# Loads of an attention phase in another order, and 24 dummy products behind the first score products

## The chip, the cores and the metric

The program runs on one core of a Trainium2 chip. The metric is the device time of one execution in microseconds (us); lower is better. Engines: TensorE (PE, with PEld for its weight loads), VectorE (DVE), ScalarE (ACT), GpSimd (POOL) and SyncE (SP), which here issues transfers.

## What is computed

Three stages follow one another: a linear attention with decay per channel, a mixture of eight experts with a sequential routing rule, and a normalised two-layer network with a residual. The first is the one that the change touches:

```
B, H, S, D = 2, 8, 768, 48
for t in range(S):
    kt, vt, rt = (k[:, :, t], v[:, :, t], r[:, :, t])
    cur = np.einsum('bhd,bhe->bhde', u[None] * kt, vt)
    y[:, :, t] = np.einsum('bhd,bhde->bhe', rt, state + cur)
    state = w[None, :, :, None] * state + np.einsum('bhd,bhe->bhde', kt, vt)
...
e = fresh_e if s == 0 or local_gate[b, s] < 0.5 else prev_e   # argmax of x @ w_gate, or the token before's
out[b, s] = p[e] * (np.maximum(x[b, s] @ w1[e], 0) @ w2[e])
...
out = x + np.maximum(norm(x) * g_ln @ w_ch1, 0) @ w_ch2
```

## The kernel before, in words

All engines run lists of instructions written out by hand, each in its own order, and meet at semaphores. The attention takes the 768 positions of the two batch entries as NT = 12 blocks of 128 rows, alternating between the two; b is the block's batch entry. For a block i there are four loads, all issued by SP on one queue: `tin` (r and k turned, so that the head dimension lies on the partitions, 512 KB), `kr` (k and r as rows, 384 KB), `vn` (v as rows, 192 KB); and once `ub` (the bonus u, broadcast to all 128 partitions, 192 KB), `wcol` (the decays), `wg` and `gcol` (small weights for later). `tin` and `kr` have three buffers each (RING), `vn` four (VRING), so a load for block i waits on semaphores until what used block i-3 (or i-4) has been consumed.

The work on a block i:

- POOL (L529 to L556): rk = r*k by rows (L535, needs `kr`), then rT of block i+1 = turned r times decay powers (L525, needs `tin`), then ks of block i (L544, needs `kr`), then the decayed state of block i-2 (L552). Before its loop it makes rT of block 0.
- DVE (L831 to L872): X of block i-2 (L836: y turned back plus the diagonal part), the masked scores sc of block i (L846, two halves), the state sum of block i-2 (L853), kT of block i+1 (L825, needs `tin`), then rku = rk times ub (L863) and its sums dg (L865).
- PE (L1119 to L1185), iteration i: score products of block i (L1128: 8 calls, 16 records in the trace), transposes of X of block i-2 (L1135), state products and value products of block i-1 (L1147, L1153), logits of block i-2 (L1166), the addition to the state (L1177), turning y of block i-1 back (L1184).
- ACT: diagonal times v in two halves (L609), copies out of PSUM (L620, L629, L632), and in iterations 2, 4, 6 and 8 the issue of half an expert's weights (L342, L344, 1536 KB each) on its own queue. In the last iterations ACT, DVE and POOL also split the first expert's weights into two parts (L359, L364).

At the start PE runs WARM_UP = 56 products of a zeroed 128x128 bf16 tile with itself (L1111), while DVE makes the tables of decay powers `wp` and `wn`. From iteration 10 on, the routing is worked out for the first eight blocks; POOL then scatters the rows of all blocks to their experts (L518), first eight, later four. The experts and the last network follow; they fill 110 to 416 us of the span.

The order of SP's loads before is a loop: for each i, `tin` i, `kr` i, then `vn` i-1 (L406 to L416).

Of the kernel before, what the change touches and what calls it, by code (L numbers as in the profile page):

```python
# [28 lines left out]
P = 128  # L29
# [5 lines left out]
def program(nc, rkT, rows_kr, rows_v, w, u, w_small, wexp, wch, gain_in, out, xsort, ysort, dims):  # L35
    B, H, S, Dh, E, F, F2 = dims
    D = H * Dh
    CH = S // P
    NT = B * CH
# [10 lines left out]
    WT = 2  # L50
    MT = WT * P
    WARM_UP = 56
    XR = (NT - GT) // WT
    FU = 512 // MT
    NU = KF // FU
# [10 lines left out]
    with ctx:  # L66
# [6 lines left out]
        bank = [ctx.enter_context(nc.psum_tensor(f"bank{i}", [P, 512], F32)) for i in range(8)]  # L73
# [8 lines left out]
        blank = sb("blank", [P, P], BF16)  # L82
# [72 lines left out]
        h2T, _ = at("raw", 0, "h2T", [P, KF2, 2, GT * P], F32R)  # L155
# [12 lines left out]
        ub, _ = at("rows", 9216, "ub", [P, H * Dh])  # L168
# [10 lines left out]
        rku, _ = at("rows", 11264, "rku", [P, H * Dh])  # L179
# [8 lines left out]
        le, _ = at("rows", 0, "le", [P, NT, E])  # L188
        sel, _ = at("rows", 1024, "sel", [P, NT, E])
        pe_, _ = at("rows", 2048, "pexp", [P, NT, E])  # L190
        keep, _ = at("rows", 3072, "keep", [B, S])
        er, _ = at("rows", 7168, "er", [B, S], BF16)
# [28 lines left out]
        s_u_in = sem("bonus_in")  # L221
# [157 lines left out]
        @block.sync  # L379
        def _(sp):  # L380
            def load_t(i):
                q = i % RING

                need(sp, s_rT, i - RING + 1)
                need(sp, s_kT, i - RING + 1)
                sp.dma_start(tin[q][:], rkT[i]).then_inc(s_t[q], 16)

            def load_kr(i):
                q = i % RING

                need(sp, s_rk, i - RING + 1)
                need(sp, s_ks, min(i - RING + 1, NT - B))
                sp.dma_start(kr[q][:], rows_kr[i]).then_inc(s_kr[q], 16)

            def load_v(i):
                q = i % VRING

                need(sp, s_yp, i - VRING + 1)
                need(sp, s_u, i - VRING + 1)
                need(sp, s_dvp, i - VRING + 1)  # L400
                sp.dma_start(vn[q][:], rows_v[i]).then_inc(s_v[q], 16)

            sp.wait_ge(s_pad, 1)
            for hh in range(2):
                sp.dma_start(wcol[hh * HALF:hh * HALF + Dh, :], w[hh]).then_inc(s_w_in, 16)
            for i in range(NT + 1):  # L406
                if i < NT:
                    load_t(i)
                    load_kr(i)
                if i == 0:  # L410
                    sp.dma_start(ub[:], u.broadcast_to([P, D])).then_inc(s_u_in, 16)
                if i > 0:
                    load_v(i - 1)
                if i == 2:
                    sp.dma_start(wg[:], w_small).then_inc(s_small, 16)
                    sp.dma_start(gcol[:], gain_in).then_inc(s_small, 16)  # L416
            split_done(sp, 0)
            load_weights(sp, 2)

            def fill_tail(e):  # L420

                end = sp.value_load(meta[0:1, M_ENDS + e:M_ENDS + e + 1], min_val=e * CAP, max_val=e * CAP + TOK)
                sp.dma_start(xsort[bass.ds(end, MT), :].rearrange("(h p) d -> p h d", p=P),
                             zeros[:].unsqueeze(1).broadcast_to([P, WT, ROW])).then_inc(s_fill, 16)

            sp.wait_ge(s_late, 1)
            sp.wait_ge(s_ends, 1)
            fill_tail(0)

            sp.wait_ge(s_fill, 16)  # L430
            sp.wait_ge(s_scat, 16 * NT)

            sp.dma_start(xrow[:], xsort[0:MT, 0:D].rearrange("(h p) d -> p h d", p=P)).then_inc(m_first, 16)
            sp.wait_ge(s_meta, 1)

            sp.sem_inc(m_in, 16)

            def load_rows(n, start):

                sp.wait_ge(m_in, (n + 1) * 16)  # L440

                sp.wait_ge(m_y, n + 1)
                sp.dma_start(X[:, bass.ds(ring_place(n), WT), :],
                             xsort[bass.ds(start, MT), :].rearrange("(h p) d -> p h d", p=P)).then_inc(m_in, 16)

            for e in range(E):
                tiles = sp.value_load(meta[0:1, M_TILES + e:M_TILES + e + 1], min_val=1, max_val=NT)
                before = sp.value_load(meta[0:1, M_BEFORE + e:M_BEFORE + e + 1], min_val=0, max_val=NT + E)
                with sp.Fori(0, tiles) as i:
                    load_rows(before + i, nc.s_assert_within(  # L450
                        i * MT + e * CAP, e * CAP, e * CAP + TOK,
                        skip_runtime_bounds_check_because="an expert's tiles begin before its rows end"))
                if e + 1 < E:
                    fill_tail(e + 1)
                    sp.wait_ge(s_fill, 16 * (e + 2))
            groups = [sp.value_load(meta[0:1, M_GROUP + g:M_GROUP + g + 1], min_val=1, max_val=NT + E)
                      for g in range(NG)]
            for g in range(NG):
                if g * GT <= ring0 < (g + 1) * GT:

                    sp.wait_ge(f_rd, 1)

                sp.wait_ge(m_free, groups[g] + 2)
                sp.dma_start(X[:, g * GT:(g + 1) * GT, :],
                             ysort[g * GT * P:(g + 1) * GT * P, :].rearrange("(j p) d -> p j d", p=P)).then_inc(f_in[g], 16)
# [612 lines left out]
        def _(pe):  # L1078
# [40 lines left out]
            for i in range(NT + 2):  # L1119
                if i < NT:  # L1120
                    b = i % B
                    pe.wait_ge(s_rT, i + 1)
                    pe.wait_ge(s_kT, i + 1)
                    need(pe, s_sc, 2 * i)
                    for n in range(NP):
                        for h in range(2):
                            q = slice(h * HALF, (h + 1) * HALF)
                            last = pe.matmul(bank[2 + h][:, n * P:(n + 1) * P], kT[b][q, n, :], rT[i % 3][q, n, :],  # L1128
                                             start=True, stop=True)
                    last.then_inc(s_scp, 1)  # L1130
                if i >= 2:
                    pe.wait_ge(s_x, i - 1)
                    need(pe, s_lg, i - 2)
                    for q in range(KD):
                        last = pe.transpose(bank[7][:, q * P:(q + 1) * P], X[:, i - 2, q * P:(q + 1) * P], ident[:])  # L1135
                    last.then_inc(s_xt, 1)
# [3 lines left out]
                if 0 <= j < NT:  # L1140
# [10 lines left out]
                    for n in range(NP):  # L1151
                        for h in range(2):
                            last = pe.matmul(bank[0][halves[h], n * P:(n + 1) * P], vn[j % VRING][:, 2 * n + h, :], sc[b][:, h, n, :],  # L1153
                                             start=False, stop=(n == NP - 1))
# [6 lines left out]
                if i >= 2:  # L1161
# [3 lines left out]
                    for q in range(KD):  # L1165
                        last = pe.matmul(bank[7][:, D:D + E + 1], xTa[:, q * P:(q + 1) * P], wg[:, q, :],  # L1166
                                         start=(q == 0), stop=(q == KD - 1))
                    last.then_inc(s_lp, 1)
                if 0 <= j < NT - B:
# [4 lines left out]
                    for n in range(NP):  # L1174
                        for h in range(2):
                            q = slice(h * HALF, (h + 1) * HALF)
                            last = pe.matmul(bank[5][q, n * Dh:(n + 1) * Dh], ks[b][:, n, q], vn[j % VRING][:, 2 * n + h, :],  # L1177
                                             start=True, stop=True)
# [15 lines left out]
            tiles, before, _, behind, more = expert_regs(pe)  # L1194
# [151 lines left out]
```

## Time and profile before

| what | value |
|---|---|
| runs | 416.61, 416.61, 418.36 us; median 416.61 |
| the profiled execution | 418.34 us |
| its span, first to last instruction | 416.7 us |
| mean granted clock of PE | 0.943 |
| busy share PE, DVE, ACT, POOL | 90%, 52%, 35%, 33% |
| attention, until the scores of block 9 | 58.5 us of the span |

All starts and stretches below are us from the start of the span. The granted clock is given as a share of full speed. A row of a timeline gives start, duration (of the whole run of instructions where it says x16), engine, line, operation and tiles, and in brackets how long the engine had been idle and what released it.

### The profile page before, as it was taken

The page shows a single profiled execution, that of the slowest core. Times are in us where ns is not written, and L with a number is a line of the kernel's source. Part 1 is how long each engine was busy: PE and PEld are TensorE (multiplying, and loading weights), DVE is VectorE, ACT ScalarE, POOL GpSimd, SP SyncE. Part 2 cuts the span into 40 slices and gives each one's busy share as a digit, 9 for nine tenths or more (in the row PEclk, how much of TensorE's full clock was granted, in tenths as well). Part 3 has the DMA queues.
Part 4 walks back from the last instruction along what each step waited for, and adds up shares of the span by engine and source line. Part 5 has one row for each costly group of instructions (what it writes and reads, how often), then busy time and mean ns, then how long its engine had stood idle before and what let it go on. Part 6 is the DMA issues. An engine that isn't in the chain of part 4 may idle for free.

```text
span 416.7 us, 7567 instructions
## 1 busy us (share of the span) xinstructions
PE 375.9 (90%) x2768; PEld 347.8 (83%) x2768; DVE 218.6 (52%) x412; ACT 146.6 (35%) x295; POOL 138.4 (33%) x134
## 2 busy tenths in 40 slices
PE   6799998660299999999999998999999999999993
PEld 5688886550299999999999997889998899988993
DVE  5687779846036647366482798675213651133110
ACT  0355676520053725438264471632002220023000
POOL 5989777384050532605235040400110000100010
PEclk9699999855589999999999999999999999999998
DMA  6989980049446774948627340600110001100000
GB/s 204 327 324 400 371 295 2 0 161 386 140 152 205 294 283 149 375 160 328 252 90 265 106 164 2 191 0 2 38 39 0 1 2 38 39 0 2 19 24 35
DMA packets 17018, 61.07 MB, mean 147 GB/s; under 512 B 2128, under 2 KB 9808, under 8 KB 14672
## 3 DMA queue, kind: packets, MB, share of 16 engines
q1 hardware_dynamic: 12240, 25.87, 17.8%
q10 hardware_dynamic: 2304, 26.74, 17.4%
q0 software_dynamic: 2432, 7.92, 5.0%
q8 instruction: 24, 0.39, 0.4%
q14 instruction: 18, 0.15, 0.1%
HBM read 49.42 MB, written 11.10 MB: 145 GB/s over the span
## 4 chain that ended last, share of the span: by engine, by line
PE 79%; DVE 8%; DMA 4%; POOL 4%; issue 3%; ACT 1%; SPq 1%; DVEq 0%; ACTq 0%; POOLq 0%
PE bank L1204 22%; PE bank L1206 22%; PE bank L1205 22%; POOL xsort L518 3%; PE bank L1128 3%; PE bank L1147 2%; PE bank L1153 2%; DMA tin<-in_rkT 2%; PE bank L1199 1%; DVE split L364 1%; PE bank L1166 1%; DMA xsort<-X,cpos 1%; PE bank L1135 1%; PE bank L1184 1%; PE bank L1177 1%
## 5 line engine op out<-in xcount | busy, mean ns | idle before, releaser
L359 ACT CAST split<-raw 128x1024 fp32r<-128x1024 f32 (+1 forms) x60 | 59.2, 1005 | 0.0
L1204 PE MATMUL bank<-xT,split 128*128 128x256 f32 x192 | 55.2, 288 | 2.1 <-DVE xT L910 2.1
L599 POOL DMA_INDIRECT out<-orow,cpos x12 | 11.6, 970 | 132.7 <-DVE orow L1039 132.7
L1205 PE MATMUL bank<-xT,split 128*128 128x256 f32 x192 | 55.0, 286 | 0.0
L1206 PE MATMUL bank<-xT,split 128*128 128x256 f32 x192 | 55.0, 286 | 0.0
L364 DVE TENSOR_TENSOR split<-raw,split 128x1024 fp32r<-128x1024 f32 (+1 forms) x40 | 51.2, 1294 | 1.9 <-ACT split L359 1.7
L1204 PE MATMUL bank<-split,h2T 128*128 128x384 f32 x144 | 48.7, 338 | 0.0
L1206 PE MATMUL bank<-split,h2T 128*128 128x384 f32 x144 | 48.2, 335 | 0.0
L1205 PE MATMUL bank<-split,h2T 128*128 128x384 f32 x144 | 48.2, 335 | 0.0
L364 POOL TENSOR_TENSOR split<-raw,split 128x1024 fp32r<-128x1024 f32 (+1 forms) x20 | 45.7, 2304 | 6.3 <-ACT split L359 6.2
L718 ACT ACTIVATE h2T<-bank 128x512 fp32r<-128x512 f32 x36 | 21.5, 598 | 72.8 <-PE bank L1206 71.7
L1051 DVE SCALAR_TENSOR_TENSOR h2T<-bank,h2T 128x512 fp32r<-128x512 f32 x36 | 24.9, 691 | 37.5 <-ACT h2T L718 37.4
L1204 PE MATMUL bank<-split,hT 128*128 128x384 f32 x128 | 43.7, 341 | 0.0
L1204 PE MATMUL bank<-split 128*128 128x512 f32 x108 | 42.1, 390 | 1.2 <-DVE split L942 1.2
L1206 PE MATMUL bank<-split,hT 128*128 128x384 f32 x128 | 42.8, 335 | 0.0
L676 ACT ACTIVATE hT<-bank 128x512 fp32r<-128x512 f32 x32 | 19.1, 597 | 67.4 <-PE bank L1206 67.4
L1205 PE MATMUL bank<-split,hT 128*128 128x384 f32 x128 | 42.8, 334 | 0.0
L1206 PE MATMUL bank<-split 128*128 128x512 f32 x108 | 42.1, 389 | 0.0
L1205 PE MATMUL bank<-split 128*128 128x512 f32 x108 | 42.1, 389 | 0.0
L958 DVE SCALAR_TENSOR_TENSOR hT<-bank,hT 128x512 fp32r<-128x512 f32 x32 | 22.0, 687 | 36.6 <-ACT hT L676 36.6
L1204 PEld LDWEIGHTS bank<-xT,split 128*128 128x128 f32 x192 | 37.6, 196 | 2.5 <-DVE xT L910 2.5
L1205 PEld LDWEIGHTS bank<-xT,split 128*128 128x128 f32 x192 | 37.6, 196 | 0.0
(161 smaller groups left out, 698.9 us busy)
## 6 DMA issues: line engine op xcount, KB each, us to landing
raw<-in_wexp ACTq DMA_DIRECT2D x14, 1536.0 KB, 9.4
tin<-in_rkT SPq DMA_DIRECT2D x12, 512.0 KB, 7.7
kr<-in_rows_kr SPq DMA_DIRECT2D x12, 384.0 KB, 6.2
raw<-in_wch ACTq DMA_DIRECT2D x2, 2304.0 KB, 9.6
xsort<-zeros SPq DMA_DIRECT2D x8, 388.0 KB, 5.3
X<-xsort SPq DMA_DIRECT2D x8, 388.0 KB, 5.9
ysort<-yrow POOLq DMA_DIRECT2D x8, 388.0 KB, 7.3
raw<-in_wexp SPq DMA_DIRECT2D x2, 1536.0 KB, 9.5
```

What stands on the lines that cost most here:

```text
L359: act.copy(hi, src).then_inc(s_hi, 1)
L364: eng.tensor_tensor(lo, src, hi.bitcast(F32), ALU.subtract).then_inc(s_lop if c < POOL_CK else s_lod, 1)
L518: pool.indirect_dma_start(out=xsort, out_offset=bass.IndirectOffsetOnAxis(ap=cpos[:, j:j + 1], axis=0), in_=X[:, j, :], in_offset=None).th ...
L599: pool.indirect_dma_start(out=out, out_offset=bass.IndirectOffsetOnAxis(ap=cpos[:, j:j + 1], axis=0), in_=orow[j % 2][:, :], in_offset=Non ...
L676: act.activation(hT[:, 0, x * FU:(x + 1) * FU, :], bank[HB[x]][:].rearrange("p (f t) -> p f t", f=FU), ACT.Relu).then_inc(m_h, 1)
L718: act.activation(h2T[:, f, 0, :], bank[HB2[f % 3]][:], ACT.Relu).then_inc(f_ra, 1)
L958: dve.scalar_tensor_tensor(out=hT[:, 1, q, :].rearrange("p f t -> p (f t)"), in0=bank[HB[x]][:], scalar=0.0, in1=hT[:, 0, q, :].rearrange( ...
L1051: dve.scalar_tensor_tensor(out=h2T[:, f, 1, :], in0=bank[HB2[f % 3]][:], scalar=0.0, in1=h2T[:, f, 0, :].bitcast(F32), op0=ALU.max, op1=AL ...
L1128: last = pe.matmul(bank[2 + h][:, n * P:(n + 1) * P], kT[b][q, n, :], rT[i % 3][q, n, :], start=True, stop=True)
L1204: pe.matmul(dst, stationary[0], moving[0], start=first, stop=False)
L1205: pe.matmul(dst, stationary[0], moving[1], start=False, stop=False)
L1206: return pe.matmul(dst, stationary[1], moving[0], start=False, stop=last)
```

## The change

SP's loads are written in another order: `tin` of block 0 and of block 1 come first, then `vn` 0, `kr` 0 and `ub`; from there, for each i, `tin` i+1, `kr` i, `vn` i. The small weights come behind the loads of i = 1. Every load keeps its own waits. On PE, 24 products of the zeroed tile with itself (STAY_UP) are put behind the score products of block 0; they write columns 0 to 127 of bank 1.

```diff
+    STAY_UP = 24
...
-            for i in range(NT + 1):
-                if i < NT:
-                    load_t(i)
-                    load_kr(i)
-                if i == 0:
-                    sp.dma_start(ub[:], u.broadcast_to([P, D])).then_inc(s_u_in, 16)
-                if i > 0:
-                    load_v(i - 1)
-                if i == 2:
+            load_t(0)
+            load_t(1)
+            load_v(0)
+            load_kr(0)
+            sp.dma_start(ub[:], u.broadcast_to([P, D])).then_inc(s_u_in, 16)
+            for i in range(1, NT):
+                if i + 1 < NT:
+                    load_t(i + 1)
+                load_kr(i)
+                load_v(i)
+                if i == 1:
                     sp.dma_start(wg[:], w_small).then_inc(s_small, 16)
                     sp.dma_start(gcol[:], gain_in).then_inc(s_small, 16)
...
                     last.then_inc(s_scp, 1)
+                if i == 0:
+                    for _ in range(STAY_UP):
+                        pe.matmul(bank[1][:, 0:P], blank[:], blank[:], start=True, stop=True)
                 if i >= 2:
```

SP's list from its start, before. tin_62, 63 and 64 are the three buffers of `tin` (blocks 0, 1, 2), kr_65 to 67 those of `kr`, vn_68 to 71 those of `vn`:

```order
L405 DMA wcol<-in_w 48x4 x2
L386 DMA tin_62<-in_rkT 128x1024
L393 DMA kr_65<-in_rows_kr 128x768
L411 DMA ub<-in_u 128x384
L386 DMA tin_63<-in_rkT 128x1024
L393 DMA kr_66<-in_rows_kr 128x768
L401 DMA vn_68<-in_rows_v 128x384
L386 DMA tin_64<-in_rkT 128x1024
L393 DMA kr_67<-in_rows_kr 128x768
L401 DMA vn_69<-in_rows_v 128x384
```

The same place now:

```order
L406 DMA wcol<-in_w 48x4 x2
L387 DMA tin_62<-in_rkT 128x1024
L387 DMA tin_63<-in_rkT 128x1024
L402 DMA vn_68<-in_rows_v 128x384
L394 DMA kr_65<-in_rows_kr 128x768
L411 DMA ub<-in_u 128x384
L387 DMA tin_64<-in_rkT 128x1024
L394 DMA kr_66<-in_rows_kr 128x768
L402 DMA vn_69<-in_rows_v 128x384
```

`tin` of block 1 moved from fifth to third place, ahead of `kr` of block 0 and of `ub`; `kr` of block 0 from third to fifth. PE's list from its start, now:

```order
L1114 MATMUL bank<-blank 128x128 x56
L1118 MATMUL bank<-ident,wn 128x128 x4
L1131 MATMUL bank<-rT_72,kT_75 128x128 x8
L1136 MATMUL bank<-blank 128x128 x24
L1131 MATMUL bank<-rT_73,kT_76 128x128 x8
L1153 MATMUL bank<-rT_72,state_84 48x128 x8
```

The 24 products stand between the scores of block 0 and those of block 1, which followed one another before. Lines of the changed kernel are 1 to 6 higher than before. POOL's list is unchanged; its order at this place matters for what follows:

```order
L525 TENSOR_TENSOR rT_72<-tin_62,wp 128x512
L535 TENSOR_TENSOR rk_77<-kr_65 128x384
L525 TENSOR_TENSOR rT_73<-tin_63,wp 128x512
L544 TENSOR_TENSOR ks_80<-kr_65,wnT 128x8x48
L535 TENSOR_TENSOR rk_78<-kr_66 128x384
L525 TENSOR_TENSOR rT_74<-tin_64,wp 128x512
```

rT of block 1 stands behind the product of `kr` of block 0.

## Rows read from the trace of the kernel before

**Rows 1.** The page, chain of waits that ended last: share of the span by engine.
```profile
PE 79%; DVE 8%; DMA 4%; POOL 4%; issue 3%; ACT 1%; SPq 1%; DVEq 0%; ACTq 0%; POOLq 0%
```

**Rows 2.** The chain in order of time: start, duration, what.
```profile
3.44 7.62 DMA tin<-in_rkT
...
12.95 2.08 PE bank L1128 x16
15.03 1.87 PE bank L1147 x16
16.90 1.52 PE bank L1153 x16
...
25.29 1.09 PE bank L1128 x16
...
26.86 1.01 PE bank L1147 x16
...
58.54 1.11 PE bank L1128 x16
```

**Rows 3.** Transfers issued from 1.9 to 2.8: count, size, us from issue to landing.
```profile
tin<-in_rkT SPq DMA_DIRECT2D x1, 512.0 KB, 3.2
kr<-in_rows_kr SPq DMA_DIRECT2D x1, 384.0 KB, 4.2
```

**Rows 4.** Transfers issued from 2.97 to 3.8 (ub began at 2.96).
```profile
tin<-in_rkT SPq DMA_DIRECT2D x1, 512.0 KB, 7.6
ub<-in_u SPq DMA_DIRECT2D x1, 192.0 KB, 6.8
```

**Rows 5.** Timeline from 1 to 21 us, single rows of it.
```profile
1.20 4.72 PE L1111 MATMUL bank<-blank 128*128 128x128 bf16 x56 [1.20 <-DVE blank L737]
...
2.49 0.43 SPq L393 DMA_DIRECT2D kr<-in_rows_kr  x1
...
7.87 0.99 POOL L535 TENSOR_TENSOR rk<-kr 128x384 f32<-128x384 f32 x1
...
9.28 1.29 DVE L846 TENSOR_TENSOR sc<-bank,causal 128x512 f32<-128x512 f32 x2 [1.77 <-PE bank L1128]
...
11.13 1.77 POOL L525 TENSOR_TENSOR rT<-tin,wp 128x512 f32<-128x512 f32 x1 [2.27 <-DMA tin<-in_rkT]
...
15.08 1.28 POOL L525 TENSOR_TENSOR rT<-tin,wp 128x512 f32<-128x512 f32 x1
...
16.28 0.68 DVE L825 TENSOR_TENSOR kT<-tin,wn 128x512 f32<-128x512 f32 x1
16.30 1.51 POOL L544 TENSOR_TENSOR ks<-kr,wnT 128x384 f32<-128x384 f32 x1
...
16.88 1.35 DVE L863 TENSOR_TENSOR rku<-rk,ub 128x384 f32<-128x384 f32 x1
...
18.27 0.55 DVE L865 TENSOR_REDUCE dg<-rku 128x8 f32<-128x384 f32 x1
...
20.04 0.56 DVE L836 TENSOR_TENSOR X<-bank,dv 128x384 f32<-128x384 f32 x1 [1.22 <-ACT dv L609]
...
20.77 0.55 PE L1135 MATMUL bank<-ident,X 128*128 128x128 f32 x3
```

**Rows 6.** Two stretches without products: busy us, then mean granted clock, DMA share, GB/s.
```profile
9.20:12.90 3.70, 0.00 (x0) 0.00 (x0) 3.11 (x4) 0.27 (x1) 1.77 (x2) 0.75 1.03 408
77.00:80.40 3.40, 0.00 (x0) 0.00 (x0) 3.30 (x10) 1.49 (x4) 0.56 (x1) 0.84 0.00 0
```

**Rows 7.** Timeline at 97 us: POOL's ninth scatter.
```profile
97.77 0.96 POOL L518 DMA_INDIRECT xsort<-X,cpos  x1 [2.37 <-DVEq L819]
```

**Rows 8.** Timeline from 45 to 57 us: a load, and the use of the kr behind it.
```profile
45.27 0.33 SPq L386 DMA_DIRECT2D tin<-in_rkT  x1
...
56.70 1.31 POOL L535 TENSOR_TENSOR rk<-kr 128x384 f32<-128x384 f32 x1
```

**Rows 9.** The transfer issued at 45.27: us from issue to landing.
```profile
tin<-in_rkT SPq DMA_DIRECT2D x1, 512.0 KB, 8.3
```

## The prediction, made before the changed kernel ran

> **What bounds the kernel now.** I read the page's chain of waits first. It is 79% TensorE (PE) [rows 1], so a us won on PE's path is a us won unless another engine is already waiting to take over. Then the chain in order of time, for the attention phase in which the change lies. It starts with one transfer: tin for block 1, issued at 3.44 and landed 7.62 later, at 11.06; next rT by GpSimd (POOL), then PE without a break until the score products of block 9 at 58.54 [rows 2]. Nothing else stands between, so the start of block 1 sets the clock for everything up to there; behind 58.54 VectorE (DVE) and POOL continue the same chain, each released by the step before.
>
> Two things are slow in that start. First, the transfer waits its turn: kr of block 0 and the broadcast row ub lie ahead of it. tin0 lands 3.2 after an issue one slot (0.46) ahead of kr0's at 2.49, so at 5.2; kr0 at 2.49 + 4.2 = 6.7 [rows 3, 5]; ub, issued one slot later at 2.96, at 9.8; tin1 at 3.44 + 7.6 = 11.06 [rows 2, 4]. ub is only 192 KB and takes 3.1 us of the queue. Second, the granted clock. Behind the first scores PE had nothing from 9.2 (the first sc product starts at 9.28, right behind the scores) to 12.95. The stretch from 9.20 to 12.90 has no product and a mean granted clock of 0.75 [rows 6]: with the two levels 1.0 and 0.5 (2.4 and 1.2 GHz) it fell at about 11.0, after 1.8 us without work. The 16 score products at 12.95 took 2.08 us against 1.09 for the same at 25.29, the state products 1.87 against 1.01, the value products 1.52 against 1.01 [rows 2]: 2.36 us lost.
>
> **The change, part by part**, in us of the profiled execution.
>
> *Landings.* The new order is tin0, tin1, v0, kr0, ub, tin2, kr1, v1. Rate, low: 384 KB of kr0 in 1.5 (5.2 to 6.7); high: 512 KB of tin1 in 1.26 behind ub (9.8 to 11.06) [rows 3, 4]. From 5.2, tin1 lands at 6.5 to 7.2, v0 at 6.9 to 7.9, kr0 at 7.9 to 9.4. I take kr0 at 8.6, the middle. ub again 3.1 behind: 11.7; tin2 1.26 more: 13.0; kr1, three quarters of that: 13.9.
>
> *Start of block 1.* POOL works in order, and rk of block 0 stands ahead of rT of block 1. rk can't start at 7.87 any more but at kr0, 8.6; it takes 0.99, rT 1.28 alone or 1.77 beside DVE's kT [rows 5]: done at 10.9 to 11.4. DVE has kT of block 1 behind sc of block 0: 9.28 + 1.29 = 10.57, plus 0.68 = 11.25 [rows 5]. Scores of block 1 start at 11.3 instead of 12.95: 1.65 gained. With kr0 at 9.4 it would be 12.0.
>
> *Dummies.* 56 such products took 4.72, so 24 take 2.0 [rows 5]; from 9.2 they end at 11.2. They go to a bank that nothing here uses and PE has no other work, so they cost nothing, at most 0.1; at half the rate for all of them they would end at 13.3 and cost 2.0, but the mean of 0.084 already contains the slow start of that row. PE is then idle for some tenths instead of 3.7 us; the clock fell only inside pauses, 1.8 us and more into them [rows 6], so I take it as up. Block 1's scores end at 11.3 + 1.09 = 12.4, state products 13.4, value products 14.4, and PE would be ready for block 2 some 4.0 us earlier than before (1.65 + 2.36).
>
> *What is late next.* Not all of that arrives. PE's transposes of X in iteration 2 (20.77 before [rows 5]) need DVE's X of block 0, and DVE has the following in order: rku of block 0 behind ub (11.7), 1.35 and dg 0.55 give 13.6 (13.2 if ub is a little earlier; I take 13.4); sc of block 1 1.29: 14.7; kT 0.68: 15.4; rku of block 1 1.35: 16.7; dg 0.55: 17.3; X 0.56: 17.8 [rows 5]. On POOL rk of block 1 waits for kr1 at 13.9 (before it ran at 14.1, so this hardly moves), then rT of block 2 1.28 to 1.77: 16.2 to 16.7; scores of block 2 end at 17.3 to 17.8. And rku depends on POOL's product beside it: at 16.88 it ended at 18.23, 0.42 behind the end of ks (16.30 + 1.51) [rows 5]. If rku of block 1 ends 0.42 behind an rT that ends at 16.7, X is done at 18.2. So the transposes start at 17.8 to 18.3. I take 18.0: **2.8 us** earlier than 20.77.
>
> The Trainium skill (SBUF — State Buffer, section "🔬 SBUF: two separate sides") says that a DVE operation with two SBUF inputs and a GpSimd operation that reads SBUF share a port pair as an exclusive lock, and the other fully blocks. The 0.42 above agrees. By that rule alone the upper end, 18.2 to 18.3, would hold and the gain would be 2.5.
>
> *From there.* PE goes round in the same steps (1.09 of scores, and 58.54 is six iterations behind 25.29, 5.54 each [rows 2]). POOL is the nearest cap: rT of block 2 ended at 16.36, PE used it at 19.7 (20.77 less the scores), a lead of 3.3 of which POOL gives up 2.8, as its own chain starts no earlier. It needs less than 5.54 a block, so the lead grows again. The later loads: kr of a block is now issued behind the next tin, later by some 1.6 us plus the transfer. tin issued at 45.27 landed 8.3 later at 53.6, kr behind it 54.5; its rk ran at 56.70 [rows 8, 9]: 2.2 of lead left, cost nothing. Issue slots on SP: the same transfers, same count.
>
> **Sum**: 2.8 gained at iteration 2, nothing given back, nothing changed behind 110 us. The profiled execution has 418.34 (span 416.7 and 1.6 around it): 415.5. Two of the three other runs have 416.61, the third 418.36, beside the profiled one. As the median is 416.61, I forecast 416.6 - 2.8 = **413.8**.
>
> **The rivals.**
>
> (a) *The gain grows in the routing stage.* PE has no product from 77.0 to 80.4 either, and the mean clock there is 0.84: it fell at about 79.3, over 2.3 us into that pause [rows 6], and PE's last block of attention ran at the low level. Moved earlier, that pause may not meet a fall. State and value products at the high level give 0.86 + 0.51 (as above) on the chain to the last places, and logits and transposes behind them more. The gain ends where POOL takes over: its scatter waited 2.37 for these places at 97.77 [rows 7], so at most 2.4 more; I take 2.0: 411.8. For it: the two falls came 1.8 and 2.3 us into their pauses, so the length of a pause alone doesn't set them. Against: the pause is as long as before. 0.14.
>
> (b) *The other level of the runs.* Runs of the unchanged kernel differ by 1.75 (416.61 and 418.36). If the changed one has most of its runs at the upper one: 415.6. 0.18.
>
> (c) *Only the transfer counts.* The dummies end too early or the loads lag, the clock falls at 11 to 13 all the same, and block 1 runs in 5.5 instead of 3.1 us. Then the gain is the 1.65 of the start: 415.0. It decides if PE's pause before block 1 is again near 1.8. 0.10.
>
> (d) *kr0 holds POOL.* By bytes kr0 is now where tin1 was. If it lands at 11.06 like tin1, rk runs to 12.05 and rT to 13.3 to 13.8: block 1 starts up to 0.9 later, and with the clock down that is 417.5; with it up 415.1. It decides from a kr0 at 10.1. Against: what made tin1 late was ub, which is now behind. 0.05.
>
> (e) *Slower: kr starves POOL in every block.* If kr lands over 11.4 after the issue of the tin ahead of it (8.3 + 0.95 + 2.2), rk is late in each of blocks 3 to 9, and POOL's lead is gone already. At 0.75 a block, seven blocks are 5.2: 413.8 + 5.2 = 419.0. For it: these transfers share the engines with the expert weights. Against: the lead of 2.2. 0.03.
>
> That the change doesn't do what it says is excluded by the order of the instructions: both moves are there.
>
> **How the numbers follow.** The forecast has 0.50, with bounds of its own of 412.9 (POOL and ub in time) to 414.4 (2.2 gained: kr0 at 9.4, or half a us taken by POOL's short lead). A measurement of this kernel can tell about 0.5% (2.1 us) from no change. Faster by more: the forecast and (a) with 0.64, and a little of (c): 0.66. Slower by more: (e), 0.03. Within: the rest, 0.31. The range reaches down to (a) and up to (b): 411.4 to 415.8; outside lie (d) in part, (e), and the far ends of (a) and (c).
>
> **What would show it.** Right: in the chain of the changed kernel rT of block 1 at about 9.6 behind rk and not behind tin; scores of block 1 at 11.3 in 1.09; the granted clock 1.00 through 11 to 20; the X transposes at 18.0; scores of block 3 near 22.5 and of block 9 near 55.7; first product of the experts 2.8 earlier. Wrong: a wait of rk for kr0 beyond 10; a clock of 0.5 between 11 and 18; POOL's rT or state as releaser of PE after iteration 3; rk waiting for kr in blocks 3 to 9. A time off by about 2 with the front as told means the clock in the routing stage.

## The result, and the profile after

The changed kernel takes 415.89 us (median of 18 runs, 414.93 to 417.23), the kernel before, timed beside it, 417.99 us (18 runs, 416.19 to 418.92). The ratio is 0.9962 with a 95% interval of 0.9949 to 0.9975: 1.6 us faster, 1.1 to 2.1 by the interval (the two medians alone differ by 2.1). That is 0.4%, inside the 0.5% that the prediction called no change. The forecast was 413.8 with a range of 411.4 to 415.8, so the time lies 0.1 above the range and 2.1 above the forecast, and the gain is a little over half of the 2.8 foreseen.

The profiled execution of the changed kernel has 415.41 us and a span of 413.8, against 418.34 and 416.7: 2.9 us between the two profiles. So these two profiles show the forecast gain and the runs don't. First the trace.

The chain of the changed kernel in order of time (start, duration, what), which answers to [rows 2]:

```profile
8.01 1.18 PE bank L1131 x16
...
9.28 1.29 DVE sc L849 x2
10.57 0.32 DVE kT L828
...
11.40 1.36 DVE rku L866
...
14.54 1.49 DVE kT L828
16.03 1.29 DVE rku L866
17.34 0.56 DVE dg L868
17.94 0.43 DVE X L839
...
18.41 0.55 PE bank L1141 x3
...
56.19 1.12 PE bank L1131 x16
...
94.57 0.96 POOL xsort L521
...
106.74 1.56 PE bank L1205 x6
```

The transfer that headed the chain is gone from it. VectorE stands in its place: from 9.28 to 18.37 it is DVE's instructions (sc and rku of block 0, then sc, kT of the next block and rku of block 1, dg, X), with pieces of up to 0.5 us between them that the chain calls issue though VectorE is at work in them, and PE's X transposes (L1141, L1135 before) start the moment that X is there, at 18.41 instead of 20.77. Scores of block 9 start at 56.19 instead of 58.54, the ninth scatter at 94.57 instead of 97.77 [rows 7], the first expert's transposes at 106.74 (109.56 before).

Timeline of the changed kernel from 8 to 19 us, single rows, which answer to [rows 5]:

```profile
8.70 1.00 POOL L538 TENSOR_TENSOR rk<-kr 128x384 f32<-128x384 f32 x1 [0.80 <-DMA kr<-in_rows_kr]
...
9.10 1.51 PE L1136 MATMUL bank<-blank 128*128 128x128 bf16 x24
...
9.66 1.27 POOL L528 TENSOR_TENSOR rT<-tin,wp 128x512 f32<-128x512 f32 x1
10.49 0.99 DVE L828 TENSOR_TENSOR kT<-tin,wn 128x512 f32<-128x512 f32 x1
10.89 1.45 POOL L547 TENSOR_TENSOR ks<-kr,wnT 128x384 f32<-128x384 f32 x1
11.40 1.35 DVE L866 TENSOR_TENSOR rku<-rk,ub 128x384 f32<-128x384 f32 x1
...
11.58 1.16 PE L1131 MATMUL bank<-rT,kT 64*128 64x128 f32 x16 [0.97 <-DVE kT L828]
...
14.20 1.28 POOL L528 TENSOR_TENSOR rT<-tin,wp 128x512 f32<-128x512 f32 x1
14.46 1.57 DVE L828 TENSOR_TENSOR kT<-tin,wn 128x512 f32<-128x512 f32 x1
...
18.41 0.55 PE L1141 MATMUL bank<-ident,X 128*128 128x128 f32 x3 [1.12 <-DVE X L839]
```

rT of block 1 waits for no tin any more but stands behind rk, which waits for kr. The 24 dummies took 1.51, not 2.0. Scores of block 1 start at 11.58 and take 1.16 to the modelled end, as at full clock.

Busy time, granted clock (third from the end), DMA share and GB/s of two stretches; the first answers to [rows 6]:

```profile
9.20:11.50 2.30, 1.42 (x24) 1.24 (x23) 2.22 (x4) 0.00 (x0) 2.30 (x3) 1.00 0.97 319
11.50:18.40 6.90, 5.45 (x84) 4.64 (x84) 6.83 (x9) 2.50 (x9) 5.13 (x5) 1.00 1.05 399
```

The clock stayed at 1.00, and in the second stretch VectorE is busy for 6.83 of 6.90 us: it sets the pace there, as the prediction's step on what is late next had it. One term of that step is off: kT of block 2, taken as 0.68 from a row in which it started just ahead of POOL's ks [rows 5], takes 1.57 here, where POOL's rT has started before it (1.55 and 1.61 in the other two profiles of this kernel).

### The profile page after: what moved, and what is told of

Its sections match the earlier page's. It is cut to its first block, busy times and chain, and to the rows that moved or that the text cites. A ratio compares the mean times of both kernels' runs of the same rounds, so it can differ in the third digit from the quotient of the medians.

```text
span 413.8 us, 7615 instructions
## 1 busy us (share of the span) xinstructions
PE 374.0 (90%) x2792; PEld 346.3 (84%) x2792; DVE 220.6 (53%) x412; ACT 146.5 (35%) x295; POOL 137.6 (33%) x134
## 3 DMA queue, kind: packets, MB, share of 16 engines
q1 hardware_dynamic: 12240, 25.87, 17.9%
## 4 chain that ended last, share of the span: by engine, by line
PE 78%; DVE 10%; POOL 4%; issue 3%; DMA 2%; ACT 1%; DVEq 0%; SPq 0%; ACTq 0%; POOLq 0%
PE bank L1210 22%; PE bank L1212 22%; PE bank L1211 22%; POOL xsort L521 3%; PE bank L1131 2%; PE bank L1159 2%; PE bank L1153 2%; PE bank L1205 1%; DVE split L365 1%; PE bank L1172 1%; DMA xsort<-X,cpos 1%; PE bank L1141 1%; DVE rku L866 1%; PE bank L1183 1%; PE bank L1190 1%
```

## The experiments

Every time is compared with the kernel before on the same chip. Where starts are compared, I use four marks: scores of block 1, X transposes of iteration 2, ninth scatter, first product of the experts.

### One part alone, and the changed kernel again

Load order alone:

```diff
-    STAY_UP = 24
+    STAY_UP = 0
```

> Loads in the new order, no dummies behind the first scores. The theory that the load order brings the scores of block 1 forward and the dummies keep the clock says: scores of block 1 start near 11.6 as in the changed kernel, but the clock falls near 11 and they take about 2.1 instead of 1.1 us; the X transposes of iteration 2, at 18.4 in the changed kernel and 20.8 before, come at 19 to 20; the time is 0.8 to 1.4 us below before. The rival, that VectorE's chain alone sets the transposes (it was busy without a pause from 10.5 to 18.4 in the changed kernel), says 18.4 to 18.8 and nearly the whole gain without any dummy.

Measured: 416.66 us, ratio 0.9997 (0.9978 to 1.0016). Timeline of this kernel, PE:

```profile
12.81 2.08 PE L1131 MATMUL bank<-rT,kT 64*128 64x128 f32 x16 [3.66 <-POOL rT L528]
...
21.00 0.55 PE L1141 MATMUL bank<-ident,X 128*128 128x128 f32 x3
```

and POOL:

```profile
10.09 0.99 POOL L538 TENSOR_TENSOR rk<-kr 128x384 f32<-128x384 f32 x1 [2.21 <-DMA kr<-in_rows_kr]
11.04 1.71 POOL L528 TENSOR_TENSOR rT<-tin,wp 128x512 f32<-128x512 f32 x1
```

In this execution kr of block 0 came 1.4 later than in the profile of the changed kernel (10.09 against 8.70), so the scores of block 1 start at 12.81, 0.1 earlier than before, with the clock down. Neither theory's numbers came: here the order gave nothing, and VectorE's chain was not what set the transposes. This is the condition of the prediction's rival (d), a kr at 10.1, though the scores don't start up to 0.9 later than before, as it said. The profiled execution is the slowest of the 12 (419.07); nine took 416.09 to 416.85 and three 418.03 or more, so this trace doesn't tell how the nine started. What is shown is that the runs gain nothing by the order alone, and that one of the slow ones has this start.

Dummies alone, in the loads' old order:

```diff
+                if i == 0:
+                    for _ in range(STAY_UP):
+                        pe.matmul(bank[1][:, 0:P], blank[:], blank[:], start=True, stop=True)
```

> Loads in the old order, 24 dummies behind the first scores. If the dummies keep the clock up over the pause of 2.3 us that remains before block 1 (10.6 to 12.95), the scores of block 1 take 1.1 us from 12.95, PE is ready 2.3 us earlier and the X transposes come near 18.6, so that nearly the whole gain (about 2 us) is there without the new order. If the pause still lets the clock fall, nothing moves: transposes at 20.8 and the time of before.

Measured: 416.15 us, ratio 0.9976 (0.9955 to 0.9998), 1.0 us faster. PE:

```profile
12.70 1.16 PE L1129 MATMUL bank<-rT,kT 64*128 64x128 f32 x16 [2.10 <-POOL rT L526]
...
15.26 1.95 PE L1157 MATMUL bank<-sc,vn 128*48 128x128 f32 x16
...
19.57 0.55 PE L1139 MATMUL bank<-ident,X 128*128 128x128 f32 x3
```

and the busy times, granted clock, DMA share and GB/s of the stretch:

```profile
12.70:16.00 3.30, 3.30 (x40) 2.80 (x42) 3.00 (x6) 1.97 (x5) 2.98 (x3) 0.74 0.86 277
```

The scores ran at full clock, the value products at half (1.95, against 1.08 in the trace of the changed kernel). A mean of 0.74 over 3.30 us means the low level for the last 1.7 of them: the clock fell at about 14.3, while PE was at work, 1.6 us after the pause of 2.1 us had ended. So the dummies put the fall off and win 1.2 of the transposes' 2.4 us, between the two outcomes that I had expected.

> The changed kernel once more, unaltered, for its place beside the others and for a second profile. Expected 415.4 to 416.0 us, 1.6 to 2.1 below before. If the spread between runs comes from where the granted clock falls and rises in the routing stage and at the first expert, this profile's start until 56 us repeats the first one within 0.1 us and any difference in span lies behind 70 us.

Measured: 415.81 us, ratio 0.997 (0.9953 to 0.9987). Its second profile has the scores of block 1 at 11.96, the transposes at 18.76, span 413.4. The start repeats within 0.35, not within 0.1 as expected: kr was ready at 9.08 instead of 8.70.

By the ratios the order alone is worth 0.1 us, the dummies alone 1.0, both 1.3 to 1.6; the intervals (0.8 either way) don't tell the last from the sum of the first two. The traces suggest how they work together: the dummies shorten the pause from the front, the new order from the back, and of these profiles only those with both have the clock at 1.00 throughout. With the order alone PE still waited 3.66 us, in an execution with a late kr.

### Filling the pause

> Loads in the old order, 56 dummies behind the first scores, which fill the pause from 9.1 to about 12.6. If the new order helps only by ending the pause before the clock falls, this one keeps the clock up through block 1 and reaches the X transposes at 18.4 to 19.0 as the changed kernel does, 1.6 to 2.0 below before. If the order is worth something by itself, they come 0.5 to 1 us later than in the changed kernel.

The edit is `STAY_UP = 56` in the kernel with the old order. In its profile the start came as the first theory has it: clock 1.00 throughout, scores of block 1 at 12.32, transposes at 18.35, as early as in the changed kernel.

```profile
9.09 3.30 PE L1134 MATMUL bank<-blank 128*128 128x128 bf16 x56
12.32 1.16 PE L1129 MATMUL bank<-rT,kT 64*128 64x128 f32 x16
...
18.35 0.55 PE L1139 MATMUL bank<-ident,X 128*128 128x128 f32 x3 [0.42 <-DVE X L837]
```

So in this execution the 2.4 us of the front were there without the order of the loads, once the pause was filled. But it had an early tin of block 1 in POOL's row:

```profile
10.08 1.27 POOL L526 TENSOR_TENSOR rT<-tin,wp 128x512 f32<-128x512 f32 x1 [1.23 <-DMA tin<-in_rkT]
```

In the first profile of the kernel before the same row starts at 11.13. With so late a tin, PE would wait beyond the dummies' end at 12.4, and no run shows whether the clock and the transposes would then be the same. The time is 417.89, ratio 1.0015 (1.0 to 1.0031), where I had expected 1.6 to 2.0 below before. In the profile the loss lies elsewhere: between the transposes of the last expert tile and those of the last network lie 21.6 us here, 19.7 in the profile of before and of the changed kernel. Of the waits from 227 to 256 us (engine and tile, releaser, total, count, longest) this kernel has this row, the changed kernel none like it:

```profile
PE bank L1208 <- issue: 1.7, 1, 1.7
```

> The changed kernel with 48 instead of 24 dummies; they reach from 9.1 to 12.1. If VectorE's chain has slack over PE in block 1, scores that start 0.5 later (12.1 instead of 11.6) move the transposes by 0 to 0.3 and the time stays within 0.3 of the changed kernel; if PE sets the start, the time is 0.5 higher.

The edit is `STAY_UP = 48` in the changed kernel. Transposes at 18.50, scores at 11.93: the front is within 0.3 of the changed kernel, as said for slack. The time is not: 416.67, ratio 0.9999 (0.9979 to 1.002), 0.9 above the changed kernel. The same stretch of the experts takes 20.6 us and has this wait:

```profile
PE bank L1212 <- issue: 0.8, 1, 0.8
```

Both differ from a kernel without this stall only by dummies at the start (32 and 24 more), and both have PE standing still 220 us later without waiting for another engine. What it is stays open, and so does whether the other executions have it; the profiles of the kernels below with 124, 50 and 68 more products don't show it.

### Where kr stands in the queue

```diff
             load_t(0)
+            load_kr(0)
             load_t(1)
             load_v(0)
-            load_kr(0)
```

> The changed kernel, but kr of block 0 is second in the queue again, ahead of tin of block 1 and v of block 0; ub stays behind them. If the spread of kr's landing (8.6 to 10.1 in four profiles with the new order) costs part of the gain, then rk of block 0 runs at 7.9 without a wait, rT of block 1 waits for its tin until 8 to 9.5 and the scores of block 1 start at 11.3 to 11.6 with less spread: 0.2 to 0.6 us below the changed kernel, 415.3 to 415.6. The rival, that VectorE's chain sets the X transposes whatever the start, says transposes at 18.2 to 18.8 and no difference.

Measured: 415.46 us (8 runs), ratio 0.9958 (0.9941 to 0.9975). POOL, and then DVE, in this kernel's timeline:

```profile
7.87 1.00 POOL L538 TENSOR_TENSOR rk<-kr 128x384 f32<-128x384 f32 x1
8.86 1.27 POOL L528 TENSOR_TENSOR rT<-tin,wp 128x512 f32<-128x512 f32 x1
10.09 1.00 POOL L547 TENSOR_TENSOR ks<-kr,wnT 128x384 f32<-128x384 f32 x1
```

```profile
11.56 0.55 DVE L866 TENSOR_TENSOR rku<-rk,ub 128x384 f32<-128x384 f32 x1
```

rk and rT wait for nothing, ks is over at 11.09, and rku of block 0, which now has no POOL product beside it, takes 0.55 instead of 1.35. The scores of block 1 start at 11.74, a little later than expected, and the transposes at 17.89, 0.5 to 1.0 ahead of the changed kernel's. The time, 0.9958 of the kernel before against 0.9962 for the changed kernel, is no different within the intervals. The trace does show a start up to 1.0 earlier with kr in second place. When kr lands isn't all of it: a kernel with the new order below (AHEAD) had kr at 9.76, the latest of those with dummies, and its transposes at 18.30, earlier than all three of the changed kernel. Its kT of block 2 started ahead of POOL's rT and took 0.74, where the changed kernel's started behind it and took 1.55 to 1.61.

Why kr is late and uneven in the new order: slices of the changed kernel from 8 to 11.

```profile
8.00:9.00 1.00, 0.99 (x16) 0.98 (x16) 0.00 (x0) 1.00 (x1) 0.30 (x1) 1.00 1.05 120
9.00:10.00 1.00, 1.00 (x20) 0.90 (x17) 0.72 (x2) 0.02 (x1) 1.00 (x2) 1.00 0.94 160
10.00:11.00 1.00, 0.61 (x12) 0.44 (x8) 1.00 (x2) 0.00 (x0) 1.00 (x2) 1.00 0.97 383
```

From 8 to 10 the transfers move 120 and 160 GB/s, a third to under a half of the 383 behind. ub, one row read for 128 partitions, is on its way then (issued at 3.91, landed 6.9 later, at 10.8). The same slices show a low rate in the other profiles with this order too; kr stands ahead of ub in the queue and lands at 8.6 to 10.1. In the kernel before, where ub is third in the queue, the slow slices are two us earlier:

```profile
6.00:7.00 1.00, 0.63 (x4) 0.42 (x4) 0.87 (x2) 0.00 (x0) 0.91 (x1) 1.00 0.99 110
7.00:8.00 1.00, 0.00 (x0) 0.03 (x1) 0.51 (x1) 0.00 (x0) 1.00 (x2) 1.00 0.81 166
```

So the slow slices move with ub. That ub also delays kr, which stands ahead of it, is my reading of this overlap. In the changed kernel's profile most of the slow time lies behind kr's landing at 8.7, and no kernel left ub out or moved it behind tin of block 2, so it is not shown.

### The clock behind the attention

> The changed kernel with 84 dummies behind the last counts and 40 more behind the reading of the tile counts, ahead of the first expert. The clock theory of the spread says that the first expert's transposes then take 0.7 instead of 1.5 us and its first products run at full clock from the start (they ran at half for 3.4 us in the changed kernel, 1.7 lost): 2.5 us less than the changed kernel, near 413.3, and a smaller spread between runs. The rival, that the spread comes from transfers, says the same spread around a mean that is lower. If the 40 reach past the landing of the first rows (106.7) they cost up to 1 us of this.

```diff
             counts(1)
+            for _ in range(AHEAD[0]):
+                pe.matmul(bank[1][:, 0:P], blank[:], blank[:], start=True, stop=True)
...
+            for _ in range(AHEAD[1]):
+                pe.matmul(bank[1][:, 0:P], blank[:], blank[:], start=True, stop=True)
             pe.wait_ge(m_first, 16)
```

AHEAD is (84, 40). Measured: 419.83 us, ratio 1.006 (1.0038 to 1.0082): 4 us slower than the changed kernel. PE at the first expert:

```profile
108.24 3.90 PE L1228 MATMUL bank<-blank 128*128 128x128 bf16 x40 [6.85 <-issue]
111.98 0.83 PE L1207 MATMUL bank<-ident,xrow 128*128 128x128 f32 x6
```

I had placed 40 dummies into a wait for the first rows that isn't free. Between the groups PE's sequencer reads ten values into registers, which takes 6.85 us; it began when the first group had run out, at 101.4, and not at 99 when the values were there. The clock fell in between, the second group ran at half, and the first expert came 5.2 later. The transposes did then take 0.83 at full clock instead of 1.54. The edit failed, but it shows that this reading is nearly as long as the wait for the rows: begun at 99.3, as on the other engines, it would end at about 106.1, and the first expert's transposes start at 106.74 in the changed kernel.

> The changed kernel with 20, 20 and 10 more dummies ahead of the X transposes of iterations 11, 12 and 13, where PE waits 1.9, 1.4 to 2.0 and 1.25 us for VectorE. If the clock's fall in this stage costs what rival (a) of the prediction says, the value products of the last block and what follows run at full clock, the last places come 1.5 to 2.0 earlier and the time is 1 to 2 us below the changed kernel, near 414.3. If POOL's scatter of the first eight blocks is what counts there, at most 0.3. If the dummies run at the low level they take up to 2.1 us, reach past the pauses and cost 0.2 to 0.8.

```diff
+                if i in ROUTING_UP:
+                    for _ in range(ROUTING_UP[i]):
+                        pe.matmul(bank[1][:, 0:P], blank[:], blank[:], start=True, stop=True)
                 if i == 0:
```

ROUTING_UP is 20 products in iterations 11 and 12 and 10 in iteration 13. Measured: 415.68 us, ratio 0.9966 (0.9951 to 0.9982), no different from the changed kernel and not the 414.3 expected. The profile shows the clock at 1.00 from 70 to 88, and POOL's ninth scatter without a wait:

```profile
92.24 0.96 POOL L522 DMA_INDIRECT xsort<-X,cpos  x1 [0.30 <-issue]
```

That is 2.3 ahead of the changed kernel's 94.57, rival (a) of the prediction at its full size, but brought about by dummies. The first expert's transposes come 1.3 earlier (105.46), the first product at 109.09; where the other 1.0 stayed I didn't follow. Behind the product the rest of the 1.3 is given back: the clock rises 6.1 us behind it, in the changed kernel 3.4 us behind, and the span behind the product is 304.6 against 303.4. That the dummies caused the late rise is not shown. The kernel with kr in second place has none of them, and in its profile the clock rises just as late, between the first product and the first short one below:

```profile
110.23 0.58 PE L1210 MATMUL bank<-xT,split 128*128 128x256 f32 x1 [2.08 <-DVE xT L913]
...
116.37 0.32 PE L1211 MATMUL bank<-xT,split 128*128 128x256 f32 x1
```

Its span behind the first product is 304.6 too.

### The kernel before and the changed one, profiled again

> The kernel before once more, unaltered, for a second profile. If each execution differs only in the landing of the first loads and in where the granted clock falls and rises, then scores of block 9 start between 58.2 and 58.9, the experts' tiles follow each other at 17.6 us, and the span is 303.3 us plus half of the time from the first expert product to the clock's rise beyond 3, behind that first product.

> As before_again: a third profile of the kernel before. Between the three, the stretch from the first expert product to the rise of the clock is expected to differ by up to 3 us and the span behind that product by up to 1.5.

> A third profile of the changed kernel. kr of block 0 lands between 8.6 and 10.1, scores of block 1 start between 11.6 and 12.8, the X transposes between 18.3 and 18.8, since VectorE's chain absorbs most of the difference; span 413.3 to 415.0, by where the clock rises at the first expert.

The marks of all profiles of these two kernels (us from the start of the span; "rise" is the time from the first expert product to the first product at full clock):

| profile | kr or tin ready | scores 1 | transposes | ninth scatter | first product | rise | behind the product | span |
|---|---|---|---|---|---|---|---|---|
| before | tin 11.1 | 12.95 | 20.77 | 97.77 | 113.18 | 3.6 | 303.5 | 416.7 |
| before, second | tin 10.1 | 12.04 | 19.18 | 95.33 | 111.51 | 2.9 | 303.2 | 414.7 |
| before, third | tin 10.8 | 12.73 | 20.92 | 98.02 | 113.53 | 4.0 | 303.7 | 417.2 |
| changed | kr 8.7 | 11.58 | 18.41 | 94.57 | 110.37 | 3.4 | 303.4 | 413.8 |
| changed, second | kr 9.1 | 11.96 | 18.76 | 94.69 | 110.08 | 2.9 | 303.3 | 413.4 |
| changed, third | kr 9.1 | 12.00 | 18.86 | 94.99 | 111.21 | 2.9 | 303.2 | 414.4 |

The kernel before doesn't have one start but at least two. In its second profile (time 416.41) tin of block 1 was there at 10.1 and the clock fell later and for a shorter time (stretches, clock third from the end):

```profile
9.20:12.90 3.70, 0.86 (x8) 0.89 (x10) 3.63 (x4) 1.28 (x1) 2.78 (x3) 0.90 1.04 411
12.90:14.40 1.50, 1.50 (x16) 1.27 (x15) 1.17 (x3) 0.57 (x3) 1.50 (x2) 0.50 1.11 371
14.40:16.20 1.80, 1.80 (x24) 1.53 (x22) 1.80 (x3) 0.44 (x2) 1.80 (x2) 0.68 0.98 370
```

It was at the low level from about 12.2 to 15.5 and not from 11.0 to 17.9 as in the first profile (from 11.8 to 18.6 in the third), and the transposes came at 19.18: 1.6 of the 2.4 us that the change wins is there without the change. In the third (418.95) they came at 20.92. The changed kernel's three starts lie within 0.45 of each other. The means of the transposes are 20.29 and 18.68, 1.6 us apart, and those of the spans 416.2 and 413.9, 2.3 apart. That the first is the gain of the timed runs is partly chance: with three profiles each the means depend on which executions were profiled.

The 18 timed runs of the kernel before fall into groups: 8 lie from 416.19 to 417.17, 10 from 417.91 to 418.92, and none between. The 75 timed later beside the experiments have 42 from 416.14 to 417.61, 27 from 417.93 to 419.15, and 6 from 414.49 to 414.89. The mean granted clock of these runs fits: it is 0.944 or less in 24 of the 27 upper ones and 0.947 or more in 44 of the other 48. With the dummies the upper group is gone: of the 30 runs of the changed kernel beside it none is above 417.23, of the 12 with the dummies alone none above 417.36, of the 12 with the order alone three are at 418.03 or more. Only the old order with 56 dummies, whose profile has the stall told above, has times that high again. That the upper group has the start of the first and third profile (418.34 and 418.95) and the middle one that of the second (416.41) is what three profiles say; it was not counted over all runs. What the six at 414.5 to 414.9 do differently no profile shows; they are as short as the changed kernel's shortest (414.92). My expectation for before_again (block 9 between 58.2 and 58.9) was wrong there: 56.89.

From the second tile on, the experts' tiles follow each other at 17.6 us in every profile. Behind the first product, in profiles without the stall told above, the span goes with the rise of the clock: 303.2 to 303.5 for a rise after 2.9 to 3.6, 303.7 after 4.0, and 304.6 after 6.1 (the kernels with the routing dummies and with kr second).

### All of it

> The changed kernel with kr of block 0 second in the queue, the 50 dummies of the routing stage, and 18 more dummies between the first expert's transposes and its first product, where PE waits 2.1 us at the low clock. If the 2.3 us that the routing dummies won up to the ninth scatter were given back because the clock rose 6.1 instead of 3.4 us behind the first product, filling this wait lets it rise earlier: products reach full clock within 0 to 3 us, the span behind the first product is 302 to 303.3, and the time is 413.5 to 414.5, 1.5 to 2 below the changed kernel. If the rise comes when it comes whatever PE does there, no better than routing_dummies (415.7).

The edit is that of kr_second and that of routing_dummies, and behind the first expert's transposes:

```diff
             moe_transpose()
+            for _ in range(18):
+                pe.matmul(bank[3][:, 0:P], blank[:], blank[:], start=True, stop=True)
```

Measured: 412.57 us (412.2 to 413.7, 6 runs), ratio 0.9886 (0.9854 to 0.9918) to the kernel before: 4.8 us below it and so about 3 below the changed kernel, more than expected. PE at the first expert:

```profile
105.06 1.54 PE L1209 MATMUL bank<-ident,xrow 128*128 128x128 f32 x6 [15.21 <-DMA xrow<-xsort]
106.40 2.12 PE L1232 MATMUL bank<-blank 128*128 128x128 bf16 x18
108.68 0.40 PE L1214 MATMUL bank<-xT,split 128*128 128x256 f32 x1 [0.16 <-DVE xT L914]
108.92 0.28 PE L1215 MATMUL bank<-xT,split 128*128 128x256 f32 x1
```

The second product already runs at 0.28, full clock, and the span behind the first is 301.9. Against the first profile of the changed kernel the first product comes 1.7 us earlier and the span behind it is 1.5 shorter. Transposes of iteration 2 came at 17.52. In the other profiles PE waits 2.1 us between transposes and products, and the clock rises 2.9 to 6.1 us behind the first product; here, with that wait filled, 0.2 us behind it. This is one profile of a kernel with three edits; the 18 products were not tried alone, so how much of the 3 us belongs to each edit is not shown.

## Why the prediction was wrong

Point by point, by its own steps.

- **Landings.** kr of block 0 was taken as 8.6, and was used at 8.70, 9.08 and 9.13 in the changed kernel, and at 9.76 and 10.09 in two kernels with the same order of loads. The bounds of 7.9 and 9.4 were too narrow: the step counted the bytes ahead of kr and took a rate from tin and from an undisturbed kr, and the transfers moved at less than half of it in the us around kr's landing.
- **Start of block 1**: 11.3 foreseen, 11.58 to 12.00 measured, 12.48 and 12.81 in the two kernels with a late kr. The gain of 1.65 was 0.9 to 1.4 against the profile that it was taken from, 0.1 to 0.5 in the two with a late kr, and 0.0 to 0.5 against the second profile of the kernel before (12.04).
- **Dummies.** They cost nothing, and the clock stayed up in every profile with both parts. Right. That the clock falls only inside pauses was wrong: in dummies_only it fell 1.6 us behind one.
- **What is late next**: the mechanism was right, a term was not. VectorE's chain set the transposes, at 18.41, 18.76 and 18.86 against 17.8 to 18.3. The step took kT of block 2 as 0.68, from a row in which it started just ahead of POOL's product; started behind rT it took 1.55 to 1.61. So even against 20.77 the gain was 1.9 to 2.4 and not 2.8. rku ended 0.41 behind ks (12.75 against 12.34), as it had by 0.42 in [rows 5], and in kr_second, without ks beside it, it took 0.55. The Trainium skill's rule of the exclusive lock (SBUF — State Buffer, section "🔬 SBUF: two separate sides") agrees with both, and with the longer kT; all three starts lie past even the later end of the range, which went with it.
- **From there**: right. Nothing was given back before block 9 (56.19 against 55.7 foreseen); no kr came late in blocks 3 to 9.
- **Sum: the step that failed.** The gain was taken from one profiled execution of 418.34 us and subtracted from a median of 416.61. The prediction had both numbers and took their difference, 1.75 us, as a level of its own that comes on top of either kernel, rival (b). The three profiles show much of it to be the very thing that the change removes: a late tin (10.8 and 11.1 against 10.1) and a clock that is low for 6.8 to 6.9 us and not 3.4. In the one profiled execution of the kernel before at 416.4, 1.6 of the 2.4 us are absent. Against the profiled execution's own time the sum gave 415.5, and the profile of the changed kernel has 415.41, the runs 415.89. That so exact a match came of a 2.8 that was 2.4 at the transposes is luck: the other 0.5 was won behind the scores of block 9, where the sum had nothing. Against the runs, the gain is 1.6. That this is because the kernel before pays the full price in a part of its executions only is what the profiles, the groups of times and the clocks agree on; the start of each timed run isn't recorded. The base was off as well: 416.61 was the median of three runs, and the medians of 11 to 33 later ones were 417.0 to 418.25.
- **Rival (a)** didn't come about by itself: the clock was at half again from 77 to 83. Made to happen, it is worth 2.3 up to the ninth scatter, 1.3 up to the first expert, and nothing that the times can tell. **(b)** has the nearest time, 415.6, by luck: the times of the changed kernel show no upper group at all. **(c)** didn't come: the clock stayed up with both parts, and the order alone gave nothing. **(d)**'s late kr came in the profile with the order alone, with the clock down. **(e)** showed nowhere, and its 0.75 us a block stands on no row.
- The chances: 0.66 for faster by over 0.5% rested on the size of 2.8; with 1.6 the result is 0.4%.

## What to carry to other kernels

When runs of the kernel before differ by as much as the gain in question, find out what differs before subtracting anything from their median: profile it two or three times and lay the same marks side by side. A loss that one profile shows may be there in only a part of the executions, and then removing it is worth that part. Price an instruction by a row in which the other engine does what it will do in the changed kernel: kT took 0.68 where it started ahead of POOL's product and 1.6 where it started behind. And a gain ahead of a stage that PE enters from a pause must be followed to the rise of the clock; in the combined kernel filling the short wait just ahead of the first real product went with a rise after 0.2 us, where a large block of dummies further ahead did harm.

## What the runs showed of the hardware

- While a transfer that reads one row of 1536 bytes into 128 partitions was under way, 120 to 160 GB/s were moved for some 2 us, where the slice behind has 383 (110 to 166 in the kernel before, two us earlier, where that transfer stands two places further ahead).
- A product of VectorE with two operands in SBUF took longer where one of GpSimd had started before it: kT 1.57 against 0.68, rku 1.35 against 0.55. Where kT started first, by 0.02, GpSimd's ks took 1.51 against 1.00.
- The granted clock fell at about 14.3 with the dummies alone in the middle of work, 1.6 us after a pause of 2.1 us had ended.
- From the first expert product to full clock it took between 2.9 and 6.1 us of the same work, from profile to profile (2.9 to 4.0 in the six of the two kernels); in the one profile with the 2.1 us ahead of it filled by dummies it took 0.2.
- Between two groups of products stood the reading of ten values into PE's registers; PE had nothing for 6.85 us there.
- Two profiles with 24 and 32 more products at the start have a stall of 0.8 and 1.7 us on PE some 220 us later, "issue" by the profile; those with 50, 68 and 124 more have none.
